# A difference of gated blocks made before the store, in place of after the load

## What was changed

A group's VectorE work gets one more operation behind `gate_of_s`: `difference(n)` overwrites the first half of `gs` (A21) with A11-A21. The store of `gs` and the fill of a buffer late in the kernel wait for it, and so does ScalarE before it reuses `gp`. The last stage loads S3 where it loaded A21, and makes S2 = A22-S3, S1 = S2+A11 and S4 = A12-S2.

```diff
             def store_gs(n):
-                sp.wait_ge(gate_s, n + 1)
+                sp.wait_ge(s3_made, n + 1)
...
                 elif b == 12:
-                    sp.wait_ge(gate_s, GROUPS)
+                    sp.wait_ge(s3_made, GROUPS)
...
                     act.wait_ge(gp_out[n % 2], 16 * (n // 2))
+                    act.wait_ge(s3_made, n - 1)
...
             def round_g2(b):
-                act.wait_ge(gs_made, 4 * (b + 1))
+                act.wait_ge(gs_made, 3 * (b + 1))
...
+            def difference(n):
+                dve.wait_ge(gate_p, n + 1)
+                dve.wait_ge(gate_s, n + 1)
+                dve.tensor_tensor(gs_sb[n % 2][:, 0, :], gp_sb[n % 2][:, 0, :], gs_sb[n % 2][:, 0, :],
+                                  ALU.subtract).then_inc(s3_made, 1)
...
             def make_gs(b):
                 dve.wait_ge(g_in[g_slot(b)], 64 * g_fills(b))
-                four_sums(g_raw[g_slot(b)], gs_made, 4 * b)
+                s3, a11, a12, a22, s1, s2, s4 = (g_raw[g_slot(b)][:, HALF * i:HALF * i + HALF] for i in range(OPS))
+                dve.tensor_tensor(s2, a22, s3, ALU.subtract).then_inc(gs_made, 1)
+                dve.wait_ge(gs_made, 3 * b + 1)
+                dve.tensor_tensor(s1, s2, a11, ALU.add).then_inc(gs_made, 1)
+                dve.tensor_tensor(s4, a12, s2, ALU.subtract).then_inc(gs_made, 1)
...
                 if n > 0 and not spread:
                     gate_of_s(n - 1)
+                    difference(n - 1)
...
                 make_c22(n)
                 if spread:
                     gate_of_s(n - 1)
+                    difference(n - 1)
...
                 if b == 8:
                     gate_of_s(GROUPS - 2)
+                    difference(GROUPS - 2)
                 if b == 9:
                     gate_of_s(GROUPS - 1)
+                    difference(GROUPS - 1)
```

More of the change, by code:

```diff
@@ L294, in attention_then_two_ffns @@
         gate_s = sem("gate_s")
+        s3_made = sem("s3_made")
         relu_p = sem("relu_p")
```

## What the kernel has to compute

```python
x = attention(q, k, v)                       # 64-token chunks, 8 heads
h = x @ moe_w_in;  x = (h * tanh(softplus(h))) @ moe_w_out
h = x @ moe2_w_in
g = np.where(h >= 1, h, np.where(h <= -1, 0.0, (h + 1) ** 2 / 4))
return g @ moe2_w_out
```

## Where the time went without the edit

| | us |
|---|---|
| median of three runs (lowest, highest) | 799.91 (799.48, 800.19) |
| the profiled execution, its span | 799.28, 797.5 |
| PE busy | 788.6 (99%) |
| DVE busy | 550.1 (69%) |
| ACT busy | 321.2 (40%) |
| DMA, q1 | 41.5% of 16 engines |

### One profiled run, no edit

How to read it: one execution, slowest core, us unless ns; L and a number is a source line. 1 busy time by engine, 2 the same in 40 slices (tenths; PEclk the granted TensorE clock), 3 DMA queues, 4 the chain that set the end, 5 groups by cost and what they waited for, 6 DMA issues and landing times.

```text
span 797.5 us, 14641 instructions
## 1 busy us (share of the span) xinstructions
PE 788.6 (99%) x6094; PEld 781.0 (98%) x6094; DVE 550.1 (69%) x931; ACT 321.2 (40%) x435; POOL 0.7 (0%) x6
## 2 busy tenths in 40 slices
PE   7999999999999999999999999999999999999998
PEld 6999999999999999999999999999999999999998
DVE  6988466537756654664455678778788899777773
ACT  6554123213313231321334446446778543333331
POOL 0000000000000000000000000000000000000000
PEclk9999999999999999999999999999999999999999
DMA  8553234234424333353132243342866456444421
GB/s 301 163 189 103 85 140 139 87 115 142 166 101 152 107 119 113 119 188 150 56 132 91 106 172 118 135 164 99 304 244 220 131 169 188 133 132 132 133 81 53
DMA packets 74659, 113.16 MB, mean 142 GB/s; under 512 B 6240, under 2 KB 47712, under 8 KB 74592
## 3 DMA queue, kind: packets, MB, share of 16 engines
q1 hardware_dynamic: 74160, 111.44, 41.5%
q10 hardware_dynamic: 432, 0.79, 0.3%
HBM read 69.21 MB, written 42.99 MB: 141 GB/s over the span
## 4 chain that ended last, share of the span: by engine, by line
PE 98%; DVE 1%; DMA 1%; issue 0%; ACTq 0%; ACT 0%
PE ps L635 9%; PE ps L636 8%; PE ps L637 8%; PE ps L617 8%; PE ps L618 8%; PE ps L616 8%; PE ps L762 8%; PE ps L764 8%; PE ps L763 8%; PE ps L669 7%; PE ps L671 7%; PE ps L672 7%; PE ps L577 1%; PE ps L545 1%; DMA raw<-k_blocks 1%; PE ps L599 0%
## 5 line engine op out<-in xcount | busy, mean ns | idle before, releaser
L917 ACT ACTIVATE raw<-ps 128x384 f32<-128x384 f32 x96 | 47.2, 492 | 259.3 <-PE ps L618 259.3
L635 PE MATMUL ps<-xg_hi,w_hi 128*128 128x384 f32 x384 | 130.2, 339 | 0.0
L636 PE MATMUL ps<-xg_lo,w_hi 128*128 128x384 f32 x384 | 128.3, 334 | 0.0
L637 PE MATMUL ps<-xg_hi,w_lo 128*128 128x384 f32 x384 | 128.3, 334 | 0.0
L618 PE MATMUL ps<-xg_hi,w_lo 128*128 128x384 f32 x380 | 127.0, 334 | 0.0
L616 PE MATMUL ps<-xg_hi,w_hi 128*128 128x384 f32 x380 | 126.9, 334 | 0.0
L617 PE MATMUL ps<-xg_lo,w_hi 128*128 128x384 f32 x380 | 126.9, 334 | 0.0
L762 PE MATMUL ps<-w_hi,xg_hi 128*128 128x256 f32 x334 | 94.5, 283 | 0.0
L764 PE MATMUL ps<-w_hi,xg_lo 128*128 128x256 f32 x334 | 94.5, 283 | 0.0
L763 PE MATMUL ps<-w_lo,xg_hi 128*128 128x256 f32 x334 | 94.5, 283 | 0.0
L1194 DVE CAST xg_hi<-raw 128x384 fp32r<-128x384 f32 x96 | 34.3, 357 | 77.0 <-PE ps L637 76.7
(11 more groups left out here) (113 smaller groups left out, 1516.1 us busy)
## 6 DMA issues: line engine op xcount, KB each, us to landing
g_scratch<-raw SPq DMA_DIRECT2D x48, 384.0 KB, 2.5
raw<-g_scratch SPq DMA_DIRECT2D x144, 128.0 KB, 2.5
sums<-raw SPq DMA_DIRECT2D x16, 896.0 KB, 5.1
raw<-sums SPq DMA_DIRECT2D x16, 896.0 KB, 5.2
raw<-w_in SPq DMA_DIRECT2D x24, 256.0 KB, 3.6
raw<-w_out SPq DMA_DIRECT2D x24, 256.0 KB, 4.4
raw<-q_blocks SPq DMA_DIRECT2D x18, 256.0 KB, 4.9
raw<-v_blocks SPq DMA_DIRECT2D x18, 256.0 KB, 3.1
```

The source lines that it names most:

```text
L635: pe.matmul(bank, wh, gh, start=(s == 0), stop=False)
L636: pe.matmul(bank, wh, gl, start=False, stop=False)
L637: mm = pe.matmul(bank, wl, gh, start=False, stop=(s == CHUNKS - 1))
```

## A guess before measuring

TensorE was taken to bound the kernel where the change acts, with VectorE counting only where a product waits. Nothing from the last stage and 8 x 0.4 = 3.2 us lost in the first gave 803.1 us, range 800.3 to 804.6.

## Timing with the edit

The kernel now needs 0.71% more time.

The kernel with the change takes 805.64 us (median of six runs, 804.93 to 806.41) and the kernel before 800.05 us in the runs beside it: the ratio is 1.0071 (95% interval 1.0061 to 1.0081), 5.6 us more. The profiled execution took 806.35 us. It reached the first gate of layer 1, where the code of both is the same, 1.7 us later than the profiled execution of before (22.6 us against 20.9). In both kernels the times scatter by about as much, and so the medians are compared here.

A forecast was written before the change was run, and what follows sets the result against it.

The forecast's parts named there:

- The work taken out of the last stage: Last stage: 36 subtractions of 419 ns, 15.1 us of VectorE time, go, none on the path, so TensorE gains nothing.
- The eight groups that also make a sum for the next pass (`make_t`): Layer 2's first stage: the difference delays the addition, TensorE waits about 0.4 us per group, 8 x 0.4 = 3.2 us.
- the move of the addition: Groups with `make_t`: waiting for the gate's end plus the difference, less overlap, moves `make_t` and the addition by 0.56 us.
- The slack: Groups with `make_t`: 0.32 us from addition's end to the last product's start; signal and weight load add 0.1 to 0.25 us wait.
- Groups without `make_t`: First stage, where nothing stands between gate and addition: the difference was expected to fit into VectorE's idle time.
- The edges of the stage: Pieces at the first stage's edges: expected to have more slack than the eight groups; no size given.
- The strongest way to no slowdown: First stage: product's start hides over 0.32 us slack, difference overlaps neighbours, waits vanish, 800.0 us; chance of within 0.2% 0.21.

## Afterwards

### Why the direction was right and the size too small

The main cause: in the first stage the difference stands ahead of the addition that the group's last product waits for, and TensorE, which is full there, stands still until the addition ends. With the difference moved behind that addition, in every group and with nothing else changed, the kernel took 800.35 us (ratio to the kernel before 1.0002, interval 0.9993 to 1.0011) against 805.64 us with the change as it was made.

Groups are counted from 0 below, and a group's length is the time from its copy of one result by ScalarE (`copy_u3`) to that of the next group, in one trace of each kernel.

- **The work taken out of the last stage was forecast to be worth nothing: right.** With those 36 operations left out alone, and no difference made (A21 stands in for S3), the kernel took 799.84 us (0.9993 to 1.0012). TensorE was busy 40.00 of 40 us there before and after; VectorE's 2.7 us less in that stretch became idle time.
- **The eight groups that also make a sum for the next pass (`make_t`) were forecast to lose about 0.4 us each, 3.2 us in all: the mechanism right, the size too small.** Seven of them lost 0.51 to 0.54 us and one 0.89, 4.6 us in all. With the difference moved behind the addition in these eight alone the kernel took 801.6 us, 4 us less. The term that was mis-sized is the move of the addition, put at 0.56 us and measured 0.67: the difference starts 0.11 us behind the end of the gate whose result it reads, and the forecast had it start at the gate's end. The slack came out about as forecast, though its parts had no row behind them. The forecast took 0.32 us up to the product's first matmul and by estimate gave back 0.1 to 0.25 us for the signal and the weight load, which left 0.16 us in its 0.4; the measured move less the measured loss is 0.13 to 0.16 us. Rows show where it lies: the product starts with its weight load, 0.15 us behind the addition's end in the kernel before, and a load that has to wait follows that end by 0.06 us.
- **Groups without `make_t` were forecast to take the difference into VectorE's idle time: true of most, false for group 1.** Groups 7 to 10 kept their 7.28 us. Group 1 had no idle time between gate and addition: the gate's input came late there, and the addition followed at once, with the product's weight load 0.06 us behind its end, so there was no slack either. It grew from 7.12 to 7.80 us, 0.68 for a move of 0.67. The forecast put these groups at nothing and showed rows of none of them.
- **The edges of the stage were forecast to have slack: not borne out in group 17, by an amount that stays open.** In the trace of the change that group lost 0.32 us. Its addition waits for a store of the buffer that it writes, a store that shares its queue with the last stage's first eight loads. The store waits for the difference now and was issued 0.66 us later behind the gate, and the addition's wait grew from 0.91 to 1.30 us. But that wait varies by itself: with the first stage unchanged there was none in a second trace, and with the difference made it was 0.49 to 1.93 us in four traces, with losses of 0.00 to 0.99 us. How much of the 0.32 us is the later store's is not shown.
- **The sum.** 0.68 + 4.59 + 0.32 = 5.59 us by the lengths of the groups, and the medians differ by 805.64 - 800.05 = 5.59. That they meet to the last digit is chance, since the times of each kernel scatter by over 1.4 us. The forecast had 3.2 (803.1 us in all): it lacked 1.4 us in the eight groups and 1.0 in the two that it had put at nothing. Its range, up to 804.6 us, had no room for groups that had not been looked at.
- **The strongest way to no slowdown, that the product hides more slack than shown, fell.** In a group with `make_t` the weight load waited for 0.56 us until the addition ended. With half the columns the difference was 0.20 us shorter (0.36 against 0.56), seven of those groups lost 0.32 to 0.34 us in place of 0.51 to 0.54, and the kernel took 803.45 us: what the operation is longer by, TensorE stands still, since the slack was used up already.

What stays open is 0.35 us in group 4. There the difference began 0.46 us behind the gate in place of 0.11, in the trace of the change and in that of the half width alike. Nothing in the rows says why, and no run took it apart.

The Trainium skill, "VectorE: DVE Perf Modes", section "The DRAIN you can't avoid", tells of eight `tensor_copy` operations that took the same time with a semaphore after each as with one after the last alone, and says that the semaphore costs nothing extra there. For the operations of this kernel the trace does not agree: the difference, which waits for the gate just ahead of it on VectorE, began 0.11 us behind the gate's end, and an operation that doesn't wait for the one ahead began 0.08 to 0.09 us before that one's end (gate at 522.93 for 0.96 us, next at 523.80). By these rows the wait is worth about 0.2 us.

### What to carry to other kernels

An operation on an engine with idle time is free only where its successor has slack; the same 24 operations cost 5.6 us ahead of the addition that TensorE waits for, and nothing measurable behind it. Measure the slack from the end of the producer to the weight load of the product, not to its first matmul, and do it in every kind of group, the first ones and the ones beside a change of stage too. Count a gap, too, where an operation waits for the one just ahead of it: here it made a move of 0.67 us where 0.56 had been forecast. An operation taken out where TensorE waits for nothing, like the sum in the last stage, buys nothing to pay with.

### What the runs showed of the hardware

- A wait of one VectorE operation for the one just ahead changes their spacing: 0.11 us of gap with it, 0.08 to 0.09 us of overlap without.
- The row of TensorE's waits gave 2.7 us for the addition, that of the weight load 6.0 us, while the ten groups that it delayed lost 5.6 us. Here the matmul's row understates the stall by half.
- The wait of an addition for a store that shares its queue with eight loads varied with no change to the stage: 0.91 us in one trace and none in another. With the store issued 0.46 to 0.66 us later behind the gate it was 0.49 to 1.93 us in four traces, and the addition began 5.73 to 6.57 us behind the store's issue.
